# Packed bf16 copies of the tokens and gated outputs as moving operands of a three-part matmul

**Profile.** One profiled execution on the slowest core, in us unless ns is written; L12 is line 12 of the kernel. 1 busy time (PEld: TensorE's weight loads), 2 busy tenths in 40 slices (PEclk: granted clock), 3 DMA queues, 4 the chain that ended last, 5 costly groups with the idle time before them and its releaser, 6 DMA issues.

```text
span 2354.9 us, 36924 instructions
## 1 busy us (share of the span) xinstructions
PE 2294.5 (97%) x14775; PEld 1339.9 (57%) x15003; DVE 1040.8 (44%) x2051; ACT 695.4 (30%) x1317; POOL 1265.2 (54%) x1193
## 2 busy tenths in 40 slices
PE   6899999999899999999999999999999999999999
PEld 4777777776455555555555555555555555555554
DVE  5987777774333343233334334333333432322232
ACT  4555555554321121111112111111111223322222
POOL 6777666662165454455555455545545575434432
PEclk9999999999999999999999999999999999999999
DMA  3133333422421231021132112212211310000001
GB/s 110 56 113 129 118 115 118 129 92 95 166 82 55 80 85 50 27 85 50 50 85 81 52 51 81 61 59 65 85 50 50 103 36 14 14 14 14 14 23 59
DMA packets 127930, 165.79 MB, mean 70 GB/s; under 512 B 6864, under 2 KB 72848, under 8 KB 127760
## 3 DMA queue, kind: packets, MB, share of 16 engines
q1 hardware_dynamic: 127760, 163.42, 22.5%
HBM read 126.07 MB, written 37.32 MB: 69 GB/s over the span
## 4 chain that ended last, share of the span: by engine, by line
PE 74%; DMA 1%; issue 0%; DVE 0%; ACT 0%; SPq 0%; ACTq 0%
PE bank L1476 41%; PE bank L1459 31%; PE bank L229 2%; DMA h_early<-h_out 1%; PE bank L1394 0%; PE bank L1482 0%; PE bank L1385 0%; DMA route_dram<-x_sum 0%; ACT h_out L237 0%; SPq L1263 0%; ACT L1536 0%; DVE route L1668 0%; DVE colsum L1663 0%; PE bank L1402 0%; DVE route L1656 0%
## 5 line engine op out<-in xcount | busy, mean ns | idle before, releaser
L1346 POOL TENSOR_TENSOR h_lo<-h_out,h_hi 128x512 bf16<-128x512 f32 x480 | 615.4, 1289 | 813.1 <-ACT h_hi L1556 813.0
L1556 ACT CAST h_hi<-h_out 128x512 fp32r<-128x512 f32 x480 | 295.5, 618 | 1074.8 <-DVE h_out L1617 1056.1
L1476 PE MATMUL bank<-h_hi,w_hi 128*128 128x512 f32 x1440 | 463.3, 443 | 0.4 <-issue 0.4
L1476 PE MATMUL bank<-h_hi,w_lo 128*128 128x512 bf16 x1402 | 377.4, 387 | 1.5
L1476 PE MATMUL bank<-h_lo,w_hi 128*128 128x512 bf16 x1395 | 365.2, 382 | 3.0
L1617 DVE SCALAR_TENSOR_TENSOR h_out<-bank,w_raw 128x512 f32<-128x512 f32 x260 | 179.9, 692 | 373.8 <-PE bank L1459 363.3
L1476 PEld LDWEIGHTS bank<-h_hi,w_hi 128*128 128x128 f32 x1440 | 270.3, 188 | 93.3 <-issue 0.8
L1638 DVE TENSOR_TENSOR x_sum<-x_sum,bank 128x512 f32<-128x512 f32 x216 | 147.0, 686 | 347.0 <-PE bank L1476 322.7
L1476 PEld LDWEIGHTS bank<-h_hi,w_lo 128*128 128x128 bf16 x1440 | 139.1, 97 | 178.6
L1476 PEld LDWEIGHTS bank<-h_lo,w_hi 128*128 128x128 bf16 x1440 | 112.6, 99 | 181.8 <-issue 97.5
L1459 PE MATMUL bank<-x_early,w_hi 128*128 128x512 f32 x588 | 207.8, 462 | 6.5 <-ACT h_out L237 6.5
(11 more groups left out here) (149 smaller groups left out, 3046.0 us busy)
## 6 DMA issues: line engine op xcount, KB each, us to landing
w_raw<-in_moe_w SPq DMA_DIRECT2D x50, 768.0 KB, 5.3
h_early<-h_out SPq DMA_DIRECT2D x124, 256.0 KB, 2.7
h_raw<-h_early SPq DMA_DIRECT2D x31, 1024.0 KB, 5.4
w_raw<-route_dram SPq DMA_DIRECT2D x96, 256.0 KB, 4.7
kq_t<-in_kq_rows SPq DMA_DIRECT2D x48, 256.0 KB, 2.6
kv<-in_kv_cols SPq DMA_DIRECT2D x24, 384.0 KB, 3.5
w_raw<-in_moe_w_in SPq DMA_DIRECT2D x4, 768.0 KB, 4.6
w_raw<-in_moe_w_out SPq DMA_DIRECT2D x4, 768.0 KB, 4.5
```

The source lines that it names most:

```text
L1346: pool.tensor_tensor(h_lo[:, s % 2, f, :], gated[:, n % 2, :], h_hi[:, s % 2, f, :].bitcast(F32), ALU.subtract).then_inc(pool_lo, 1)
L1476: m = pe.matmul(bank[:, 4 + kc, :], w, g_in, start=n + f == 0, stop=n == PARTS - 1 and f == FC - 1)
L1556: act.copy(h_hi[:, s % 2, f, :], gated[:, n % 2, :]).then_inc(act_h, 1)
```

**Timings so far.**

| | before |
|---|---|
| median of 3 runs | 2354.57 us (2354.02 to 2356.03) |
| the profiled execution | 2356.73 us |
| span of its profile | 2354.9 us |
| TensorE matmuls | 2294.5 us busy (97%) |
| VectorE | 1040.8 us (44%) |
| ScalarE | 695.4 us (30%) |
| GpSimd | 1265.2 us (54%) |
| TensorE busy from 900 to 1200 us | 298.47 us of 300, granted clock 1.00 |
| TensorE busy from 300 to 600 us | 294.06 us of 300 |

**Task.**

```python
def _moe_ref(x, w_gate, w1, w2):          # x: 3072 tokens x 384, 8 experts, 1024 hidden
    logits = x @ w_gate
    P = np.exp(logits - logits.max())
    for _ in range(8):                     # Sinkhorn
        P /= P.sum(1, keepdims=True) + 1e-09
        P /= P.sum(0, keepdims=True) + 1e-09
        P *= N / E
    for e in range(E):
        h = np.maximum(x @ w1[e], 0.0)
        out += P[:, e:e + 1] * (h @ w2[e])
    return out

def _moe2_ref(x, w_in, w_out):            # 384 -> 2048 -> 384
    h = x @ w_in
    return (h * (1.0 / (1.0 + np.exp(-1.702 * h)))) @ w_out

def reference(...):
    x = _attn_ref(q, k, v, beta)           # delta rule, 4 x 8 heads, 768 steps, head size 48
    x = _moe_ref(x.transpose(0, 2, 1, 3).reshape(3072, 384), ...)
    return _moe2_ref(x, ...)
```

**Change tried.** ScalarE writes a packed bf16 copy of the turned tokens (`x_early_16`, `x_late_16`), of every gated tile (`h_16`) and of the tokens of the second net. The low by high products stream these copies; the high by low products still take the upper halves of the high weights. New semaphores order the copies before the products, and VectorE waits for the copy before it writes a gated tile's buffer again.

```diff
@@ -58,9 +58,9 @@
     return bass.AP(halves.tensor, halves.offset + 1, [*halves.ap[:-1], [2, halves.ap[-1][1] // 2]])
 
 
-def part(n, w_hi, w_lo, x_hi, x_lo):
-
-    return ((w_hi, x_hi), (upper(w_hi), x_lo), (w_lo, upper(x_hi)))[n]
+def part(n, w_hi, w_lo, x_hi, x_lo, x_16):
+
+    return ((w_hi, x_hi), (upper(w_hi), x_lo), (w_lo, x_16))[n]
 
 
 def wait(eng, sem, value):
@@ -163,6 +163,7 @@
         w1_lo = [sb(f"w1_lo{n}", [P, KC, FH], BF16) for n in range(2)]
         x_early = sb("x_early", [P, KC, EARLY_TOK], F32R)
         x_early_lo = sb("x_early_lo", [P, KC, EARLY_TOK], BF16)
+        x_early_16 = sb("x_early_16", [P, KC, EARLY_TOK], BF16)
         w_raw = sb("w_raw", [P, 2, KC * FH])
         h_out = sb("h_out", [P, RING, TB])
         route = sb("route", [P, NT, E])
@@ -207,6 +208,8 @@
         pe_rows, act_rows, st_r = sem("pe_rows"), sem("act_rows"), sem("st_route")
         ld_r = [sem(f"ld_route_slot{n}") for n in range(RING)]
         act_x, pool_x = sem("act_next_x"), sem("pool_next_x")
+        act_t16, act_x16, act_h16, act_n16 = map(
+            sem, ("act_turn_early_16", "act_turn_late_16", "act_h_16", "act_next_x_16"))
         act_sig, dve_g, pool_lo, stored = map(sem, ("act_sig", "dve_g", "pool_lo", "stored"))
         pe_t, act_t, dve_t = map(sem, ("pe_turn_early", "act_turn_early", "dve_turn_early"))
         ld_w1e, act_w1e, pool_w1e = map(sem, ("ld_w1_early", "act_w1_early", "pool_w1_early"))
@@ -221,11 +224,12 @@
                 pe.wait_ge(pool_w1e, KC * (i + 1))
                 if n < IN_ATTENTION:
                     pe.wait_ge(dve_t, TT * (blk + 1))
+                    pe.wait_ge(act_t16, TT * (blk + 1))
             for m in parts:
                 n_part, kc = m // KC, m % KC
                 at_f, at_t = slice(f * P, (f + 1) * P), slice(blk * TB, (blk + 1) * TB)
                 w, x_in = part(n_part, w1_hi[i % 2][:, kc, at_f], w1_lo[i % 2][:, kc, at_f],
-                               x_early[:, kc, at_t], x_early_lo[:, kc, at_t])
+                               x_early[:, kc, at_t], x_early_lo[:, kc, at_t], x_early_16[:, kc, at_t])
                 last = pe.matmul(bank[:, b, 0:TB], w, x_in, start=m == 0, stop=m == KC * PARTS - 1)
             if KC * PARTS - 1 in parts:
                 last.then_inc(pe_e, 1)
@@ -548,12 +552,14 @@
                     def logit_products(b, to):
 
                         pe.wait_ge(dve_t, TT * (b + 1))
+                        pe.wait_ge(act_t16, TT * (b + 1))
                         pe.wait_ge(dve_gate, 2)
                         at_t = slice(b * TB, (b + 1) * TB)
                         for n in range(PARTS):
                             for kc in range(KC):
                                 w, x_in = part(n, gate_hi[:, kc, :], gate_lo[:, kc, :],
-                                               x_early[:, kc, at_t], x_early_lo[:, kc, at_t])
+                                               x_early[:, kc, at_t], x_early_lo[:, kc, at_t],
+                                               x_early_16[:, kc, at_t])
                                 m = pe.matmul(bank[0:E, to, 0:TB], w, x_in, start=n + kc == 0,
                                               stop=n == PARTS - 1 and kc == KC - 1)
                         m.then_inc(pe_lt, 1)
@@ -716,6 +722,11 @@
                         act.copy(x_early[:, :, t * P:(t + 1) * P],
                                  bank[:, b, 0:DM].rearrange("p (k t) -> p k t", k=KC)).then_inc(act_t, 1)
 
+                    def turned_16(t):
+                        act.wait_ge(act_t, t + 1)
+                        act.copy(x_early_16[:, :, t * P:(t + 1) * P], x_early[:, :, t * P:(t + 1) * P].bitcast(F32)
+                                 ).then_inc(act_t16, 1)
+
                     def flipped(b, at):
                         act.wait_ge(pe_logit, b + 1)
                         act.copy(logit[:, b * TT:(b + 1) * TT, :],
@@ -737,6 +748,11 @@
 
                             if (item := slots(p)[TURN_AT]) is not None:
                                 turned(item[1], bank_of(item))
+
+                        def turn_16():
+
+                            if (item := slots(p)[TURN_AT]) is not None:
+                                turned_16(item[1])
 
                         def flip():
 
@@ -772,6 +788,7 @@
                         turn()
                         levels(4, 1)
                         levels(4, 0)
+                        turn_16()
                         levels(5, 1)
                         levels(5, 0)
                         if pre is not None:
@@ -1148,8 +1165,10 @@
 
         x_late = sb("x_late", [P, KC, TOK - EARLY_TOK], F32R)
         x_late_lo = sb("x_late_lo", [P, KC, TOK - EARLY_TOK], BF16)
+        x_late_16 = sb("x_late_16", [P, KC, TOK - EARLY_TOK], BF16)
         h_hi = sb("h_hi", [P, 2, FC, TB], F32R)
         h_lo = sb("h_lo", [P, 2, FC, TB], BF16)
+        h_16 = sb("h_16", [P, 2, FC, TB], BF16)
         w2_hi = [sb(f"w2_hi{n}", [P, FC, DM], F32R) for n in range(2)]
         w2_lo = [sb(f"w2_lo{n}", [P, FC, DM], BF16) for n in range(2)]
         x_sum = sb("x_sum", [P, KC, EARLY_TOK])
@@ -1171,13 +1190,13 @@
         LATE = range(ET, NT)
 
         def x_block(c, kc, b):
-            early, late = ((x_early, x_late), (x_early_lo, x_late_lo))[c]
+            early, late = ((x_early, x_late), (x_early_lo, x_late_lo), (x_early_16, x_late_16))[c]
             if b < NB - 2:
                 return early[:, kc, b * TB:(b + 1) * TB]
             return late[:, kc, b * TB - EARLY_TOK:(b + 1) * TB - EARLY_TOK]
 
         def x_tile(c, t):
-            return (x_late, x_late_lo)[c][:, :, (t - ET) * P:(t - ET + 1) * P]
+            return (x_late, x_late_lo, x_late_16)[c][:, :, (t - ET) * P:(t - ET + 1) * P]
 
         def sums(b):
 
@@ -1388,9 +1407,11 @@
 
                 def logits_t(b):
                     pe.wait_ge(dve_lo, TT * (b + 1) - ET)
+                    pe.wait_ge(act_x16, TT * (b + 1) - ET)
                     for n in range(PARTS):
                         for kc in range(KC):
-                            w, x_in = part(n, gate_hi[:, kc, :], gate_lo[:, kc, :], x_block(0, kc, b), x_block(1, kc, b))
+                            w, x_in = part(n, gate_hi[:, kc, :], gate_lo[:, kc, :],
+                                           *(x_block(c, kc, b) for c in range(3)))
                             m = pe.matmul(bank[0:E, BT_T + b % 2, 0:TB], w, x_in, start=n + kc == 0,
                                           stop=n == PARTS - 1 and kc == KC - 1)
                     m.then_inc(pe_lt, 1)
@@ -1447,6 +1468,7 @@
                                 pe.wait_ge(pool_w, 2 * hn)
                             if hn == FFN0:
                                 pe.wait_ge(pool_x, KC * (b + 1))
+                                pe.wait_ge(act_n16, KC * (b + 1))
                         if u == 0:
                             pe.wait_ge(act_e, EARLY)
                         else:
@@ -1455,7 +1477,7 @@
                         for n in range(PARTS):
                             for kc in range(KC):
                                 w, x_in = part(n, w1_hi[hn % 2][:, kc, at_f], w1_lo[hn % 2][:, kc, at_f],
-                                               x_block(0, kc, b), x_block(1, kc, b))
+                                               *(x_block(c, kc, b) for c in range(3)))
                                 m = pe.matmul(bank[:, f, :], w, x_in, start=n + kc == 0,
                                               stop=n == PARTS - 1 and kc == KC - 1)
                         m.then_inc(pe_m1, 1)
@@ -1466,13 +1488,14 @@
                     if s % NB == 0:
                         pe.wait_ge(pool_w, 2 * hn + 1)
                     pe.wait_ge(pool_lo, FC * (s + 1))
+                    pe.wait_ge(act_h16, FC * (s + 1))
                     for kc in range(KC):
                         wait(pe, dve_acc, KC * (s - 1) + kc + 1)
                         at_m = slice(kc * P, (kc + 1) * P)
                         for n in range(PARTS):
                             for f in range(FC):
                                 w, g_in = part(n, w2_hi[hn % 2][:, f, at_m], w2_lo[hn % 2][:, f, at_m],
-                                               h_hi[:, s % 2, f, :], h_lo[:, s % 2, f, :])
+                                               h_hi[:, s % 2, f, :], h_lo[:, s % 2, f, :], h_16[:, s % 2, f, :])
                                 m = pe.matmul(bank[:, 4 + kc, :], w, g_in, start=n + f == 0,
                                               stop=n == PARTS - 1 and f == FC - 1)
                         m.then_inc(pe_m2, 1)
@@ -1510,6 +1533,10 @@
                     act.copy(x_tile(0, t), bank[:, 2 + i % 2, 0:DM].rearrange("p (k t) -> p k t", k=KC)
                              ).then_inc(act_hi, 1)
 
+                def turned_16(t):
+                    act.wait_ge(act_hi, t - LATE[0] + 1)
+                    act.copy(x_tile(2, t), x_tile(0, t).bitcast(F32)).then_inc(act_x16, 1)
+
                 def flipped(b):
```

(10 more changed lines are left out.)

**Outcome.** New time over old: 0.9897, so faster.

The changed kernel takes 2330.49 us (median of 4 runs, 2328.1 to 2334.67), the kernel before 2355.3 us (median of 4 runs, 2354.02 to 2356.61). The ratio is 0.9897, with a 95% interval of 0.9879 to 0.9914: faster by 1.0%, 24.8 us.

The account below looks back on a forecast made before the run. The prediction took TensorE's matmuls times their pitch to bound the kernel behind the attention. From 2354.6 us it took off 20 (between 14 and 24) and added 2 for copies: about 2336 us, range 2326 to 2353 us.

Parts of the forecast that it names:

- TensorE sets the time behind the attention: Behind the attention: TensorE busy 298 us of each 300 us, so time is matmuls times pitch; other engines only keep up.
- The pitch read from the blocks: Low by high products: strided block 228 ns a product, packed 219 ns; 8.4 ns off each of 2880 gives 24 us.
- The weaker reading of 14 us: Low by high products: only the 5 ns between mean lengths, 387 and 382 ns, is gained, 14 us in all.
- The copies cost 2 us: ScalarE's added copies: 1 us allowed in the attention and 1 us in the routing; feed-forward casts fit its idle time.
- The forecast's way to a slower end: Whole kernel: pitch independent of stride, 24 token copies of 0.5 us wholly on the path, 2366 us; chance of slower 0.09.
- The first-layer products run early: Ahead of the feed-forward stages: 372 of the 2880 low by high products run early and gain from packed reads too.

**Why the prediction was right, with two terms mis-sized.**

The main cause of the 24.8 us is the stride of four bytes in the moving operand of the low by high products. With everything that the change added kept in place and the strided view read again, the kernel took 2356.83 us, ratio to before 1.0004. With no copies at all and the same four-byte buffer read packed, it took 2329.41 us, ratio 0.9889, against 0.9897 of the changed kernel. With a second product of the three made strided it took 2382.08 us. In the traces the feed-forward stages last 1706.0 us before, 1683.3 us after and 1728.6 us with two strided products. That is 22.7 us less and 22.6 us more over 2508 products, about 9 ns for each product of 512 columns. With the start of the stages left out, where the granted clock was 0.78 before and 0.61 after in the first 8 us, it is 23.7 us over 2484 products, 9.5 ns each at a granted clock of 1.00, the 2.4 GHz level. With the copies written and not read this stretch lasts as long as before within 0.1 us.

**TensorE sets the time behind the attention, so a change of its pitch counts in full.** Right: 22.7 of the 24.8 us came off there, and 298 us of each 300 us were busy already. In the last layers, where ScalarE also computes the sigmoid, TensorE stayed busy for 400 of 400 us (1900 to 2300 us).

**The pitch read from the blocks, 228 against 219 ns, makes 8.4 ns a product and 24 us.** Right, and a little low: the stages show 9.1 ns, and 9.5 ns where the clock was 1.00 throughout. The timeline is rounded to 0.01 us, which leaves some 2 ns in each such pitch, so that it agrees within about 1 ns is partly luck. The length of the whole stage divided by its count is the surer reading.

**The weaker reading of 14 us, from mean lengths 5 ns apart.** This step missed. The mean of the packed product, 382 ns, is raised by the first product of each block: in the block at 2341.43 us of the trace below it lasts 392 ns, and others of the block 379 ns. These are the rows by instruction of the kernel with copies not read (ns min/median/max), near the end of the span:

```profile
L1499 PE MATMUL bank<-h_hi,w_lo x47: 386/387/388, 2307.1 to 2353.8; 128*128 128x512 bf16 x47
L1499 PE MATMUL bank<-h_lo,w_hi x46: 379/379/392, 2306.2 to 2352.9; 128*128 128x512 bf16 x46
```

By the medians a strided and a packed product are 8 ns apart, which agrees with the pitch. The forecast took 20 us, between 14 and 24, as the gain of all 2880 products, and that was too small because of this 5 ns: by the 9.1 to 9.5 ns they are worth 26 to 27 us (an estimate, as the early ones stand ahead of the stages measured).

**The copies cost 2 us.** Over-sized. In the feed-forward stages ScalarE went from 53 to 99 us of 300 us (900 to 1200 us), and nothing waited for it more than before. Behind the first second-layer product the stages took 1664.4 us with copies and 1664.3 us without them, both packed, and 1688.2 and 1688.1 us, both strided: no cost there. The 24 token copies took 0.53 us each, as estimated. In the attention the traces put their cost at 0.1 us with the copies written and not read, and at 1.0 us between the changed kernel and the one that reads packed without copies. Over the whole kernel the two pairs of medians give 0.9 and 1.1 us, which no interval separates from nothing. The forecast's way to a slower end was the copies on the path and no gain from the packed reads. Neither half was found: with all copies and the strided reads the ratio to before was 1.0004, and the packed reads gave the gain.

**The first-layer products run early, in the attention and the routing, give their part.** In the attention they did: the late tokens were cast at 567.4 us instead of 570.1 us. The routing doesn't pass this on reliably. In the profiled execution ScalarE waited there 8.3 us for a store of early results, and the feed-forward stages began at 649.34 us against 648.95 us before. By the medians some 2 us of the gain lie ahead of these stages (24.8 - 22.7). No other execution of the changed kernel has a trace; that its routing lost less there is argued from that difference and was not seen. Packed reads alone don't bring the wait. It also stands in the traces of the two slower kernels with the copies not read (8.8 us) and with two strided products (8.6 us), and it is missing with the same buffer packed. From ScalarE's last write of `h_out` in the attention to the first feed-forward product, the three traces with the wait took 61.9, 60.0 and 59.2 us, the three without it 58.2 to 58.7 us. What decides whether the wait comes is not known.

On the rule by which a stride costs or doesn't: the Trainium skill's page SBUF — State Buffer, in the section Door 1: The DMA port swizzle, gives SBUF lines of 16 bytes and says that one can stride for free up to 8 bf16. By that a view with a step of 2 bf16 should cost nothing. These runs differ: 9 ns for each product of 512 columns, and the measurement decides. The same passage says that each access that crosses to a new line pays a penalty. The strided view crosses twice as often as the packed one, so that sentence would fit the sign of the effect; no run here tests it.

The offset of the view, the sharing of the buffer with the fp32r product, the placement of the new tiles, the values streamed and the low weights were each ruled out by a run. A stride of more than four bytes was not tried. What in the chip takes the 9 ns is open. So is whether the fp32r product, whose values also lie four bytes apart, pays the same, and whether the strided view of the high weights costs anything: their loads took 99 ns before and 98 ns after, beside 97 and 98 ns for the packed low weights, and lie beside running matmuls. Neither was tried.

**What to carry to other kernels.**

A bf16 view into four-byte values saves a buffer and a cast, but as a moving operand it costs TensorE about 4% of a 512-column product (9 of some 220 ns, here); where TensorE is the limit and ScalarE is idle, a packed copy pays for itself. When the same product runs packed and strided side by side in one trace, the gain can be read ahead of the change: compare block lengths, or medians by instruction, and not means. A gain of TensorE ahead of a stage that waits for stores may not arrive, so take it from the stage where TensorE is never short of work, and begin to count where the granted clock is the same in both traces: here the lower clock in the first 8 us (0.61 after, 0.78 before) hid about 1 us of the gain.

**What was not expected of the hardware.**

That a stride of four bytes costs TensorE at all, in so regular a way: 23.7 us for one product in three and 22.7 us for the next, behind the first second-layer product, whatever the offset or the buffer. And that doubling ScalarE's casts to 99 us of every 300 us left GpSimd's subtraction (1289 to 1284 ns) and VectorE's gating (692 ns in both) as they were, though they work on the same tiles at the same time.
